# Expert layer: the next token tile is scaled, split and transposed at the head of a step instead of in its middle

### What does this kernel compute?

```python
e_idx = np.argmax(logits, axis=1)
for e in range(E):
    mask = e_idx == e
    h = np.maximum(x[mask] @ w1[e], 0.0)
    ye = h @ w2[e]
    out[mask] = gate_w[mask, None] * eom[mask, e, None] * ye
```

### What was edited?

The orders within a step change; every operation, its operands and the semaphores that it waits for and raises stay. PE transposes x of tile m + 1 ahead of the first product of tile m (only in step 0 does it stay behind it). ACT copies that transposed x out of PSUM and makes the high half of x of tile m + 2 right behind the issue of the h transpose, ahead of the weight halves and the ReLU. DVE makes the low half of x of tile m + 2 right behind the scale, ahead of the weight halves, the weight reduction and the low half of h.

```diff
     def _(pe):
+        def turn(m, u):
+            n = m + 1
+            pe.wait_ge(xlow_done, n + 1)
+            wait(pe, xT_ready, n)
+            for c in range(KC):
+                for h in range(2):
+                    to = (2 * c + h) * P
+                    mm = m_.transpose(ps_x[:, to:to + P], x16[:, h, c * P:(c + 1) * P], t.ident16[:])
+            mm.then_inc(xT_ps, 1)
...
+            early = not (isinstance(m, int) and m == 0)
+            if past is None and alive(m, u, past, 1) and early:
+                turn(m, u)
             if past is None and alive(m, u, past, 0):
                 pe.wait_ge(t.wsplit_done, need)
                 pe.wait_ge(xT_ready, m + 1)
...
-            if past is None and alive(m, u, past, 1):
-                n = m + 1
-                (the same transposes)
+            if past is None and not early:
+                turn(m, u)
...
     def _(act):
...
+            if past is None and alive(m, u, past, 1):
+                act.wait_ge(xT_ps, m + 2)
+                wait(act, h_ps, 2 * m)
+                a.copy(xT[1 - u][:].bitcast(F32), ps_x[:].bitcast(F32)).then_inc(xT_ready, 1)
+            if past is None and alive(m, u, past, 2):
+                n = m + 2
+                act.wait_ge(xscale_done, n + 1)
+                wait(act, xT_ps, n)
+                act.sem_inc(passed, 1)
+                a.copy(t.ids[:, bass.ds(n, 1)], x_sb[u][:, DM:DM + 1])
+                a.activation(x16[:, 0, :], x_sb[u][:, 0:DM], ACT.Copy, scale=xscale[:, 0:1]).then_inc(xhigh_done, 1)
             (high halves of w2; ReLU)
-            (the copy to xT)
             (high half of h)
-            (the high half of x)
             (high halves of w1)
...
     def _(dve):
...
                 dve.sem_inc(xscale_done, 1)
+            if past is None and alive(m, u, past, 2):
+                dve.wait_ge(xhigh_done, m + 3)
+                v.scalar_tensor_tensor(x16[:, 1, :], x_sb[u][:, 0:DM], xscale[:, 0:1], x16[:, 0, :],
+                                       ALU.mult, ALU.subtract).then_inc(xlow_done, 1)
             (low halves of w2; largest of w2; low half of h)
-            (the low half of x)
             (scales and low halves of w1; largest of w1)
```

More of the change, by code:

```diff
@@ L1341, in step @@
                     a.activation(ps_h[:, u, half, :], ps_h[:, u, half, :], ACT.Relu, scale=DOWN).then_inc(h_ready, 1)
[L1342 to L1345, removed]
             if past is None and alive(m, u, past, 0):
@@ L1350, in step @@
                 a.copy(h16[:, 0, :], ps_h[:, u, :, :].rearrange("p a f -> p (a f)")).then_inc(hhigh_done, 1)
[L1351 to L1357, removed]
             if past is None and steps(m):
@@ L1414, in step @@
                                 ALU.subtract).then_inc(hlow_done, 1)
[L1415 to L1418, removed]
             if isinstance(m, int) and m == -1:
```

### Where does the old version spend its time?

How to read it: one execution, slowest core, us unless ns; L and a number is a source line. 1 busy time by engine, 2 the same in 40 slices (tenths; PEclk the granted TensorE clock), 3 DMA queues, 4 the chain that set the end, 5 groups by cost and what they waited for, 6 DMA issues and landing times. The chain is left out here.

```text
span 1596.2 us, 25806 instructions
## 1 busy us (share of the span) xinstructions
PE 1438.3 (90%) x7665; PEld 750.5 (47%) x7666; DVE 809.7 (51%) x1427; ACT 541.2 (34%) x827; POOL 216.7 (14%) x328
## 2 busy tenths in 40 slices
PE   5978973787969888999959999999999999999998
PEld 4867863333424333444424444444444444444443
DVE  4978897674676756433333242424243434343323
ACT  2645543343433343333223232323232232323222
POOL 5774622011111111211100000000000000000000
PEclk9988987799989999999979999999999999999999
DMA  9585923566365662434420010100000000000000
GB/s 294 128 255 163 291 87 121 165 186 173 85 183 173 176 178 69 112 89 106 93 79 27 1 53 1 53 0 36 16 26 26 26 26 26 26 26 0 25 2 27
DMA packets 138760, 144.86 MB, mean 91 GB/s; under 512 B 87632, under 2 KB 104016, under 8 KB 136400
## 3 DMA queue, kind: packets, MB, share of 16 engines
q1 hardware_dynamic: 45904, 91.55, 17.7%
q10 hardware_dynamic: 83200, 20.98, 7.4%
q0 software_dynamic: 9600, 31.63, 6.1%
HBM read 91.35 MB, written 31.81 MB: 77 GB/s over the span
## 5 line engine op out<-in xcount | busy, mean ns | idle before, releaser
L1565 PE MATMUL ps_hf<-yT,wi 128*128 (+1 forms) x1728 | 397.4, 380 | 0.0
L1578 PE MATMUL ps_o<-wo,act 128*128 128x512 f16 x1728 | 396.5, 379 | 0.9 <-DVE act L1711 0.9
L1706 DVE SCALAR_TENSOR_TENSOR act_f<-ps_hf,unit,sig 128x512 f32<-128x512 f32 x144 | 108.1, 751 | 377.4 <-ACT sig L1629 376.8
L1578 PEld LDWEIGHTS ps_o<-wo,act 128*128 128x128 f16 x1728 | 168.9, 98 | 205.3 <-DVE act L1711 1.9
L1290 PE MATMUL ps_he<-w,xT_e 128*128 x960 | 229.0, 398 | 37.3 <-issue 15.2
L1565 PEld LDWEIGHTS ps_hf<-yT,wi 128*128 128x128 f16 x1728 | 168.1, 98 | 195.1 <-issue 1.3
L1629 ACT ACTIVATE sig<-ps_hf,h_scale 128x512 f32<-128x512 f32 x144 | 99.0, 688 | 385.3 <-PE ps_hf L1565 385.3
L1310 PE MATMUL ps_ye<-w,hT_e 128*128 x960 | 222.0, 389 | 0.8 <-DMA hT_e<-h 0.6
L1290 PEld LDWEIGHTS ps_he<-w,xT_e 128*128 128x128 f16 x960 | 95.9, 102 | 166.2 <-issue 67.6
L1711 DVE TENSOR_TENSOR act<-act_f,act 128x512 f16<-128x512 f32 x144 | 99.8, 693 | 106.8 <-ACT act L1640 106.8
L1310 PEld LDWEIGHTS ps_ye<-w,hT_e 128*128 128x128 f16 x960 | 94.3, 100 | 111.7 <-issue 12.6
(11 more groups left out here) (215 smaller groups left out, 1155.0 us busy)
## 6 DMA issues: line engine op xcount, KB each, us to landing
raw<-in_moe_w SPq DMA_DIRECT2D x16, 2048.0 KB, 9.3
x_sb<-x_sorted POOLq DMA_DIRECT2D x44, 258.0 KB, 4.0
raw<-in_k SPq DMA_DIRECT2D x12, 768.0 KB, 9.5
raw<-in_v SPq DMA_DIRECT2D x12, 768.0 KB, 11.6
y_in<-y_rows SPq DMA_DIRECT2D x9, 1024.0 KB, 4.9
out<-o_sb SPq DMA_DIRECT2D x9, 1024.0 KB, 3.8
w<-in_q SPq DMA_DIRECT2D x8, 640.0 KB, 8.8
w<-in_q SPq DMA_DIRECT2D x8, 512.0 KB, 9.4
```

What stands on the lines that cost most here:

```text
L1565: mm = m.matmul(ps_h[:, f % 2, :], t.wi16[:, wh, c, f * P:(f + 1) * P], yT[:, par, (2 * c + yh) * GROUP:(2 * c + yh + 1) * GROUP] if isins ...
L1578: mm = m.matmul(ps_o[:, j, :], act16[ah][f % 2][:, j * P:(j + 1) * P], t.wo16[:, wh, f, :], start=(f == 0 and ah + wh == 0), stop=(f == FC ...
L1706: v.scalar_tensor_tensor(act_f[f % 2][:], ps_h[:, f % 2, :], unit[:, b:b + 1], sig[f % 2][:], ALU.mult, ALU.mult).then_inc(act_done, 1)
```

### How fast was the old version?

| | before |
|---|---|
| median of three runs | 1601.97 us (1595.55 to 1606.61) |
| the profiled execution | 1597.97 us, span 1596.2 us |
| PE busy in the span | 1438.3 us (90%) |
| DVE busy | 809.7 us (51%) |
| ACT busy | 541.2 us (34%) |
| first product of the experts, L1290 | 960 matmuls, 229.0 us busy, 37.3 us idle before |
| second product, L1310 | 960 matmuls, 222.0 us busy, 0.8 us idle before |
| high half of the weights on ACT, L145 | 32, 62.3 us |
| low half of the weights on DVE, L154 | 32, 73.8 us |
| largest of the weights on DVE, L135 | 14, 61.9 us |

### What was expected?

PE was taken to bound the expert stage only without weight conversion. Of 49 us of PE idling half, 24, would be freed, plus 5 from the clock, less about 10 for coupling: some 19 us, 1602 to 1583 us, range 1566 to 1603.

### Faster or slower?

Run time went up by 1.3%.

The changed kernel takes 1621.7 us (median of four, 1618.97 to 1624.91) against 1601.57 us before: a ratio of 1.0128, 95% interval 1.0088 to 1.0168. It is slower by 20 us.

What follows compares the result with a forecast made beforehand.

Steps and rivals of the forecast that it cites:

- What bounds the kernel: Expert stage: PE is the bound only without weight conversion, busy all 70 us there; with conversion it works 56.25.
- The sum: Converting steps: half of 49 us idle freed, 24; clock gives back 5; new coupling takes about 10; some 19 us gained.
- 5 us that the clock would give back: PE in converting steps: idle time also costs clock, so less idling may return 5 us.
- The wait at the first product: PE, converting steps: waits 15.2 and 12.1 us, mostly for the transposed x's copy; part of 49 us, about half freed.
- The wait at the transposes: PE, converting steps: waits 35.4 us for x's low half, 21.9 without the first tile; part of 49, about half freed.
- The coupling of DVE and ACT: Converting steps: DVE meets ACT twice a step, so some waiting moves to h and weights; takes about 10 us.
- The way to the other side: Converting steps: blocked ACT holds DVE's weight halves, all gain and 10 us more go, 1612 us; slower by over 1%: 0.09.
- its first link: Converting steps: ACT, behind the h transpose's issue or waiting for DVE's scale, holds DVE's weight halves; no separate size.
- The last link: Converting steps: weights arrive later and PE waits for them instead; no separate size.

### Why was the prediction wrong?

The prediction was 1583 us and a clear gain; measured were 1621.7 against 1601.57, a loss of 20 us. The main cause, as far as the runs show it, is the new order of ACT and DVE around x: a round trip from the scale on DVE to the high half on ACT and back to the low half on DVE at the head of each step, with ACT's weight halves waiting behind it. With that order in place the kernel lost wherever PE transposed x, and a run that changed only what DVE does between the scale and the low half of x took 1608.18 us, against 1600.98 for the kernel before measured beside it: about 13 of the 20 us are back. The other 7 us stay open.

**What bounds the kernel.** The prediction said that only the steps with weight conversion could move, and that was right: in a stretch of 70 us without conversion PE is busy 70.00 us in both kernels, and 19.2 of the 19.8 us that the stage lost lie between the w1 halves of the second expert and those of the eighth.

**The sum.** The prediction added up 24 us of PE's waiting that would be freed and 5 us that the clock would give back, less 10 us for a new coupling of ACT and DVE. PE's idle time in the expert stage rose by 18.5 us instead (59.9 to 78.4). The clock gave nothing back: the stage ran at a mean granted clock of 0.94 in both kernels, and PE was busy 464.01 us instead of 462.70.

**The wait at the first product.** It was expected to shrink once the transposed x is copied early. It did, from 27.3 us to 0.9.

**The wait at the transposes.** This is the first step that failed. In the kernel before PE waited there 21.9 us for the low half of x (the first tile left out), and the prediction counted this, with the 27.3, among 49 us of which half would be freed. It rose to 63.1. The low half of x did move ahead within DVE's own step (it began 7.9 to 8.1 us behind the w1 halves of an expert instead of 14.2 to 16.0), but PE now asks for it one product earlier, ahead of a product whose x is ready. Between h and the x that PE waits for, DVE now does the w1 halves, the output tile, the scale and the meeting with ACT. With PE's order alone changed the kernel took 1628.69 us, against 1597.06 for the kernel before measured beside it, a loss of 32 us.

**The coupling of DVE and ACT.** This is the second step that failed, and it holds the main cause. The prediction named the coupling and priced it at 10 us without a row for the price. x's scale on DVE, its high half on ACT and its low half on DVE became a round trip that each step makes at its head, with nothing of DVE's between. Between the conversions DVE waited 29.8 us for ACT at x, which it hadn't before; 14.3 us of that were taken off other waits, 1.7 us of busy time and a little more waiting elsewhere came on top, and this part of the stage got 19.2 us longer. From the w1 halves of the fourth expert to those of the fifth it was 44.9 us instead of 41.3, and 3.7 us of waiting at x stood in it. In the kernel before DVE was busy 30.8 of these 41.3 us, with no single wait over 2.6 us, which suggests that there was little to absorb another wait.

How far this is shown. Moving PE's transposes into the middle of the product cut PE's wait at them from 52.0 to 13.0 us and changed neither the time (1621.04 us) nor that stretch (45.1 us); putting them back behind the product gave 1629.01 us and 44.7 us. So with ACT and DVE in the new order, PE's place for the transposes isn't what holds the pace. Changing only the meeting of DVE and ACT did move the time: with the scale of x made ahead of the output tile instead of behind it, the kernel took 1608.18 us. Moving x ahead of h alone, where DVE had a wait anyway, cost nothing (1601.3 us).

The round trip has two sides, DVE waiting for ACT's half of x and ACT waiting for DVE's scale with its weight halves behind it. In the run at 1608.18 us the low half of x came no earlier (8.15 us behind the w1 halves, against 8.10), but the w2 halves did (10.22 us against 10.94): in the steps with w2 halves it was ACT's side that ended last. In that run as in the whole change the w2 halves began 4.0 to 4.5 us behind the last operation of the scale, before 1.9 to 2.6. That side alone isn't the cause, though: with the w2 halves put back ahead of x the kernel took 1622.21 us, and the low half of x then began 13.1 to 13.9 us behind the w1 halves instead of 7.9 to 8.1. A run with both halves of x on DVE took 1614.17 us, which can't be told clearly from the whole change.

The order of ACT and DVE isn't the only way to lose, either. PE's early transposes alone cost as much as that order alone (1628.69 and 1629.01 us), and the stretch of 41.3 us is 44.5 us there too, with the added wait at h instead of at x. Both together cost less than either, which fits early transposes that need the early x.

**The way to the other side.** The prediction's rival was ACT, held by the issue of the h transpose or by the scale, holding DVE's weight halves so that PE waits for weights, 1612 us. The direction was right, and so was its first link: the w2 halves did begin some 2 us later behind the scale. That doesn't show in the sum of DVE's waits for weight halves (29.2 and 30.3 us between the conversions), because the low half of x and the wait for it now fill part of that time. The last link was wrong: PE's wait for weights stayed (9.4 and 9.6 us), and the loss reached PE as its wait for x.

The Trainium skill, "PSUM — Partial Sum Buffer", section "Engine vs sequencer instructions", states that the queues of ScalarE and VectorE are strictly first in, first out, and that matmuls start and complete in program order. The traces agree: PE's product stood 7.30 us behind transposes that weren't ready, though its own x had been there for all but some 0.5 us of that, and ACT waited 45.7 us between the conversions for the scale of x with ReLU and weight halves behind it.

### What carries over to other kernels?

Moving an operation ahead in each engine's step doesn't make a chain shorter when the chain crosses engines: look at what stood between its links, because that was the work that hid the crossing. Before bringing a chain of A, B, A to the head of a step, ask whether engine A has anything to do while B works; the sum of busy shares (here DVE at 43.5 of 70 us) doesn't tell, the idle time between two marks of the slowest steps does. Ask too what B has standing behind its wait for A (here ACT's weight halves), for that is held as well. And a wait that shrinks on the engine one looks at (27.3 to 0.9 us) is no gain until the distance between two such marks shrinks too.

### What did the runs show of the hardware?

A wait can change its label without changing its length: the wait of DVE for ACT's weight halves was 17.2 us under ACT's name and 12.0 under "issue" before, and 30.3 under ACT's name alone after. Putting the w2 halves back ahead of x was expected to take half of it away; it only brought the second label back (17.3 and 14.6 us in the whole stage).

The scaling of the output tile needs a register load on DVE ahead of it (the number of the expert). Behind a long operation no idle time showed there: in the kernel after the load ran at 450.5 us, while the low halves were still at work (447.38 to 451.99), and the tile began at 451.91. In the run that put the tile behind the short operations of the scale, each of which waits for the one before, the load began only when they were done: their last one ended at 447.40, the load ran from 447.6 for 0.34 us, its register operations to 448.5, and the tile began at 448.56, behind 1.16 us of "issue". In a step with 1.96 us the load took 1.08 us. Together that was 25.5 us in 18 steps between the conversions.

The issue of the h transpose held ACT's queue for 1.3 to 7.1 us (median 1.9) in the kernel after; the copy of x at 471.25 us came right behind an issue that began at 464.25 and took 6.82 us.
